# Tail of a fused convolution and two MLPs: four buffers in turn, other instruction orders, the last output product in two parts

**Profile.** The page is one execution under the profiler, slowest core; times in us unless marked ns, Lnnn a source line. Parts: engine busy times, 40 slices in busy tenths (PEclk is TensorE's granted clock), DMA queues, the critical chain, the costliest instruction groups (busy, mean ns, idle before and its releaser), DMA issues.

```text
span 1218.5 us, 18294 instructions
## 1 busy us (share of the span) xinstructions
PE 1182.2 (97%) x5130; PEld 962.6 (79%) x5130; DVE 1164.8 (96%) x1785; ACT 1173.4 (96%) x2233; POOL 1071.5 (88%) x833
## 2 busy tenths in 40 slices
PE   6999999999999999999999999999999999999976
PEld 4777788888888888888888888888888888888754
DVE  6999999999999999999999999999999999998997
ACT  6899999999999999999999999999999999999996
POOL 5879989898998999989898998989989899988774
PEclk9999999999999999999999999999999999999998
DMA  4400000000000000010000000000000000000000
GB/s 134 160 1 10 1 24 1 23 10 18 6 1 24 8 23 1 1 31 1 22 1 22 10 1 23 1 23 10 1 22 1 23 1 14 1 1 14 1 14 13
DMA packets 10021, 21.17 MB, mean 17 GB/s; under 512 B 1600, under 2 KB 1856, under 8 KB 9920
## 3 DMA queue, kind: packets, MB, share of 16 engines
q1 hardware_dynamic: 9632, 20.00, 5.5%
q10 hardware_dynamic: 288, 0.01, 0.0%
HBM read 13.72 MB, written 6.29 MB: 16 GB/s over the span
## 4 chain that ended last, share of the span: by engine, by line
PE 77%; ACT 10%; DVE 6%; issue 5%; POOL 2%; DMA 0%; ACTq 0%; POOLq 0%; DVEq 0%
PE h L283 38%; PE y0b_acc L300 4%; PE y0b_acc L301 4%; PE y0a_acc L295 4%; PE y0a_acc L296 4%; PE y0a_acc L297 4%; PE y1a_acc L295 4%; PE y1a_acc L296 4%; PE y1a_acc L297 4%; PE y1b_acc L301 4%; PE y1b_acc L300 4%; ACT g_hi L465 2%; ACT num L373 2%; ACT rsq L414 1%; ACT sqr L389 1%
## 5 line engine op out<-in xcount | busy, mean ns | idle before, releaser
L410 POOL TENSOR_TENSOR den<-den,sqr 128x512 f32<-128x512 f32 x248 | 357.2, 1440 | 100.7 <-ACT den L384 93.2
L459 POOL TENSOR_TENSOR g_lo<-g,g_hi 128x512 fp32r<-128x512 f32 x255 | 331.2, 1299 | 3.6 <-ACT g_hi L465 3.6
L366 POOL TENSOR_TENSOR g_lo<-r,g_hi 128x512 fp32r<-128x512 f32 x235 | 309.5, 1317 | 4.8 <-ACT g_hi L465 3.2
L400 DVE SCALAR_TENSOR_TENSOR num<-num,coef,h 128x512 f32<-128x512 f32 x256 | 191.4, 748 | 8.9
L395 DVE TENSOR_TENSOR num<-num,h 128x512 f32<-128x512 f32 x256 | 174.8, 683 | 10.9 <-ACT num L373 4.7
L373 ACT ACTIVATE num<-h,coef 128x512 f32<-128x512 f32 x256 | 181.5, 709 | 0.2
L437 DVE SCALAR_TENSOR_TENSOR h<-num,coef,h 128x512 f32<-128x512 f32 x240 | 179.7, 749 | 0.2
L465 ACT ACTIVATE g_hi<-g 128x512 fp32r<-128x512 f32 x256 | 166.5, 650 | 10.6 <-DVE g L444 2.6
L352 DVE SCALAR_TENSOR_TENSOR r<-r,h 128x512 f32<-128x512 f32 x235 | 160.8, 684 | 8.1 <-ACT r L345 7.4
L414 ACT ACTIVATE rsq<-den 128x512 f32<-128x512 f32 x248 | 158.6, 640 | 7.5 <-POOL den L410 4.8
L430 DVE SCALAR_TENSOR_TENSOR den<-den,h 128x512 f32<-128x512 f32 x240 | 163.1, 680 | 0.8 <-ACT h L426 0.4
(11 more groups left out here) (114 smaller groups left out, 2942.5 us busy)
## 6 DMA issues: line engine op xcount, KB each, us to landing
stage_w<-w_pack SPq DMA_DIRECT2D x16, 448.0 KB, 3.4
raw_a<-x_a SPq DMA_DIRECT2D x16, 259.0 KB, 3.3
out<-y_a SPq DMA_DIRECT2D x16, 256.0 KB, 2.7
out<-y_b SPq DMA_DIRECT2D x16, 128.0 KB, 2.4
raw_b<-x_b SPq DMA_DIRECT2D x14, 129.5 KB, 2.7
raw_b<-x_b SPq DMA_DIRECT2D x4, 65.5 KB, 4.2
tap_ab<-taps ACTq DMA_DIRECT2D x1, 7.0 KB, 3.3
coef<-coefs ACTq DMA_DIRECT2D x1, 3.0 KB, 4.3
```

The lines of the kernel that those rows point to most:

```text
L366: eng.tensor_tensor(g1_lo[t % 2][:, :], gated(t)[:, :], f32(g1_hi[t % 2][:, :]), ALU.subtract).then_inc(S["g1lo"], 1)
L400: eng.scalar_tensor_tensor(out=n, in0=n, scalar=a1, in1=h2_of(t), op0=ALU.add, op1=ALU.mult).then_inc(S["num1"], 1)
L410: eng.tensor_tensor(den_of(t), den_of(t), sqr[t % 2][:, :], ALU.add).then_inc(S["den_sum"], 1)
L459: eng.tensor_tensor(g2_lo[t % 2][:, :], g2[t % 2][:, :], f32(g2_hi[t % 2][:, :]), ALU.subtract).then_inc(S["g2lo"], 1)
```

**Starting point.**

| what | value |
| --- | --- |
| median of three runs (lowest, highest) | 1220.9 us (1220.65, 1221.25) |
| the profiled execution: its time, its span | 1220.49 us, 1218.5 us |
| busy share of the span: TensorE, VectorE, ScalarE, GpSimd | 97%, 96%, 96%, 88% |
| granted TensorE clock, mean of the span | 0.995 of full |
| bytes moved | 21.17 MB |

**Task.**

```python
def _attn_ref(x, weight):            # softmax over 7 taps, then a causal convolution, heads of 24 columns
    ...                              # x: 2 x 4096 x 192
def _moe_ref(x, w_in, w_out):        # 8192 tokens, 192 -> 2048 -> 192
    h = x @ w_in
    g = h * np.clip(h + 3.0, 0.0, 6.0) / 6.0
    return g @ w_out
def _moe2_ref(x, w_in, w_out, a, b):
    h = x @ w_in
    h2 = h * h
    h3 = h2 * h
    P = a[0] + a[1] * h + a[2] * h2 + a[3] * h3
    Q = 1.0 + np.abs(b[0]) * np.abs(h) + np.abs(b[1]) * h2
    g = P / (Q + 1e-06)
    return g @ w_out
def reference(**kwargs):             # _moe2_ref(_moe_ref(_attn_ref(...)))
    ...
```

**Patch.**

1. For the last 20 tiles (from tile 236, `DEEP`) the denominators, numerators and squares use four buffers in turn instead of two; the added ones are staging and convolution buffers that are free by then.
2. The tail's order of stages is new, with a table of its own (`TURN`) for the three steps in which the first layer has just ended; there TensorE may make h two tiles ahead. The `den_sum` of the last tile moves from VectorE to GpSimd; its `g2lo` stays on VectorE.
3. After the output products of tiles 251, 252 and 253 TensorE makes three, three and two spare products, whose results nobody reads.
4. The last output product starts its three "hi" passes at `g2hi`, and then does the `y_b` pass of "lo" ahead of the `y_a` pass; `y2b_move` of the last block waits for the `y_b` part alone.
5. `store_y` issues the store of `y_a` first.

```diff
 SPARE = 240
+DEEP = SPARE - 4
+TURN_END = SPARE + 2
 END = {
     "sync": [("store_y", SUM2, 1)],
-    "tensor": [("in2", 0), ("out2", 4)],
-    "scalar": [("x2b_hi", SUM1, 0), ("y1a_out", SUM1, 0), ("sq2", 0), ("rsq2", 1), ("x2a_hi", SUM1, 0),
-             ("y2a_out", SUM2, -1), ("rec2", 1), ("abs2", 0), ("lin2", 0), ("g2hi", 2), ("y2b_move", SUM2, -2)],
-    "vector": [("num2", 1), ("x2b_res", SUM1, 0), ("g2lo", 4), ("num1", 1), ("g_neg", 2), ("y2b_sum", SUM2, -1),
-             ("x2b_lo", SUM1, 0), ("newton", 1), ("den_sum", 0), ("g_first", 1)],
-    "gpsimd": [("x2a_lo", SUM1, 0), ("den_sum", 0), ("g2lo", 2)],
+    "tensor": [("in2", 1), ("out2", 5)],
+    "scalar": [("rsq2", 1), ("x2b_hi", SUM1, 1), ("abs2", 0), ("sq2", 0), ("y1a_out", SUM1, -2), ("rec2", 1),
+             ("y2a_out", SUM2, -1), ("g2hi", 2), ("lin2", 0), ("y2b_move", SUM2, -2), ("x2a_hi", SUM1, -2)],
+    "vector": [("num2", 1), ("g2lo", 3), ("x2b_res", SUM1, 3), ("x2b_lo", SUM1, 5), ("y2b_sum", SUM2, -1),
+             ("g_neg", 2), ("num1", 1), ("newton", 1), ("g_first", 1)],
+    "gpsimd": [("g2lo", 3), ("den_sum", 0), ("x2a_lo", SUM1, 1)],
+}
+TURN = {
+    "sync": [("store_y", SUM2, 1)],
+    "tensor": [("out2", 4), ("in2", -2)],
+    "scalar": [("y1a_out", SUM1, 0), ("x2b_hi", SUM1, -2), ("y2a_out", SUM2, -1), ("x2a_hi", SUM1, 0),
+             ("rsq2", 1), ("abs2", 0), ("sq2", 0), ("rec2", 1), ("y2b_move", SUM2, 0), ("lin2", 0), ("g2hi", 2)],
+    "vector": [("num2", 1), ("num1", 1), ("x2b_res", SUM1, -2), ("x2b_lo", SUM1, -1), ("g_neg", 2), ("g2lo", 3),
+             ("newton", 1), ("y2b_sum", SUM2, -2), ("g_first", 1)],
+    "gpsimd": [("x2a_lo", SUM1, -2), ("den_sum", 0), ("g2lo", 2)],
 }
+KEEP = {4: 3, 3: 3, 2: 2}
...
         def den_of(t):
-            return ((den + r1)[t % 4] if t >= SPARE else den[t % 2])[:, :]
+            return (den[t % 2] if t < DEEP else (den + stage_w)[t % 4])[:, 0:BLK]
+        def num_of(t):
+            return (num[t % 2] if t < DEEP else (num + [conv_a, conv_b])[t % 4])[:, :]
+        def sqr_of(t):
+            return (sqr[t % 2] if t < DEEP else (sqr + [stage_w[2], raw_a[0]])[t % 4])[:, 0:BLK]
+        def wait_buffer(eng, t, used, *others):
+            if t < DEEP + 2:
+                after(eng, S[used], t - 1)
+            elif t < DEEP + 4:
+                for name, count in others:
+                    eng.wait_ge(S[name], count)
+            else:
+                eng.wait_ge(S[used], t - 3)
...
-            eng.wait_ge(S["g2lo"], t + 1)
-            out_product(eng, 1, t, g2_hi[t % 2], g2_lo[t % 2], ("y2a_out", "y2b_sum")) \
-                .then_inc(S["n2_done"], 1)
+            if t < NT - 1:
+                eng.wait_ge(S["g2lo"], t + 1)
+                out_product(eng, 1, t, g2_hi[t % 2], g2_lo[t % 2], ("y2a_out", "y2b_sum")) \
+                    .then_inc(S["n2_done"], 1)
+                for i in range(KEEP.get(NT - 1 - t, 0)):
+                    idle = max(t, NT - H_BANKS)
+                    if i == 0 and idle > t:
+                        eng.wait_ge(S["num1"], idle + 1)
+                        eng.wait_ge(S["abs2"], idle + 1)
+                    eng.matmul(h2_of(idle), wout[1][:, 0:P], win_hi[1][:, 0:BLK], start=True, stop=True)
+                return
+            g_hi, g_lo, c = g2_hi[t % 2], g2_lo[t % 2], (NF - 1) * WO
+            a_hi, b_hl, a_lo = (wout[1][:, c + i:c + i + P] for i in (0, DA, DA + P))
+            eng.wait_ge(S["g2hi"], NT)
+            eng.matmul(ya_acc[1][:, :], a_hi, g_hi[:, :], start=False, stop=False)
+            eng.matmul(ya_acc[1][:, :], a_lo, g_hi[:, :], start=False, stop=False)
+            eng.matmul(yb_acc[1][:, :], b_hl, g_hi[:, :], start=False, stop=False)
+            eng.wait_ge(S["g2lo"], NT)
+            eng.matmul(yb_acc[1][:, :], b_hl, g_lo[:, :], start=False, stop=True).then_inc(S["n2b_done"], 1)
+            eng.matmul(ya_acc[1][:, :], a_hi, g_lo[:, :], start=False, stop=True).then_inc(S["n2_done"], 1)
...
         def den_sum(eng, t):
-            if (t == NT - 1) != (eng is nc.vector):
-                return
             eng.wait_ge(S["abs2"], t + 1)
             eng.wait_ge(S["sq2"], t + 1)
-            if t == NT - 1:
-                eng.wait_ge(S["den_sum"], t)
-            eng.tensor_tensor(den_of(t), den_of(t), sqr[t % 2][:, :], ALU.add).then_inc(S["den_sum"], 1)
+            eng.tensor_tensor(den_of(t), den_of(t), sqr_of(t), ALU.add).then_inc(S["den_sum"], 1)
...
         def y2b_move(eng, k):
-            eng.wait_ge(S["n2_done"], (k + 1) * NF)
+            if k == NB - 1:
+                eng.wait_ge(S["n2b_done"], 1)
+            else:
+                eng.wait_ge(S["n2_done"], (k + 1) * NF)
...
         def store_y(eng, k):
             cols = bass.ds(k // 2 * BLK, BLK)
+            eng.wait_ge(S["y2a_out"], k + 1)
+            eng.dma_start(out[0:DA, k % 2, cols], y_a[1][:, :]).then_inc(d_out_a, 16)
             eng.wait_ge(S["y2b_sum"], k + 1)
             eng.dma_start(out[DA:DA + DB, k % 2, cols], y2_b[:, :]).then_inc(d_out_b, 16)
-            eng.wait_ge(S["y2a_out"], k + 1)
-            eng.dma_start(out[0:DA, k % 2, cols], y_a[1][:, :]).then_inc(d_out_a, 16)
...
-                plan = START if p < START_END else BEGIN if s < 0 else RAMP if p < RAMP_END else MIDDLE if p < END_AT else END
+                plan = START if p < START_END else BEGIN if s < 0 else RAMP if p < RAMP_END else MIDDLE if p < END_AT else TURN if s < TURN_END else END
```

More of the change, by code:

```diff
@@ L242, in build_program @@
                    h2_done lin2 abs2 sq2 num2 num1 den_sum rsq_done rec newton g_first g_done
-                   g2hi g2lo n2_done
+                   g2hi g2lo n2_done n2b_done
                    wi_hi wo_hi w_in_done w_out_done
@@ L371, in lin2 @@
             eng.wait_ge(S["h2_done"], t + 1)
-            after(eng, S["g_first"], t - 1)
-            eng.activation(num[t % 2][:, :], h2_of(t), ACT.Identity, bias=a2, scale=reg_a3) \
+            wait_buffer(eng, t, "g_first", ("cs_a_lo", NB), ("cs_b_lo", NB))
+            eng.activation(num_of(t), h2_of(t), ACT.Identity, bias=a2, scale=reg_a3) \
                .then_inc(S["lin2"], 1)
@@ L377, in abs2 @@
             eng.wait_ge(S["h2_done"], t + 1)
[L378 to L383, removed]
+            wait_buffer(eng, t, "g_done", ("w_in_done", 2 * n_chunks), ("w_out_done", 2 * n_chunks))
             eng.activation(den_of(t), h2_of(t), ACT.Abs, scale=reg_b0).then_inc(S["abs2"], 1)
@@ L387, in sq2 @@
             eng.wait_ge(S["h2_done"], t + 1)
-            after(eng, S["den_sum"], t - 1)
-            eng.activation(sqr[t % 2][:, :], h2_of(t), ACT.Square, scale=reg_b1_root).then_inc(S["sq2"], 1)
+            wait_buffer(eng, t, "den_sum", ("w_in_done", 2 * n_chunks), ("w_out_done", 2 * n_chunks),
+                        ("conv_a_tap", K * NB))
+            eng.activation(sqr_of(t), h2_of(t), ACT.Square, scale=reg_b1_root).then_inc(S["sq2"], 1)
         def num2(eng, t):
@@ L393, in num2 @@
             eng.wait_ge(S["sq2"], t + 1)
-            n = num[t % 2][:, :]
+            n = num_of(t)
             eng.tensor_tensor(n, n, h2_of(t), ALU.mult).then_inc(S["num2"], 1)
@@ L436, in g_first @@
                 eng.wait_ge(S["num1"], t + 1)
-            eng.scalar_tensor_tensor(out=quotient(t), in0=num[t % 2][:, :], scalar=a0, in1=quotient(t),
+            eng.scalar_tensor_tensor(out=quotient(t), in0=num_of(t), scalar=a0, in1=quotient(t),
                                      op0=ALU.add, op1=ALU.mult).then_inc(S["g_first"], 1)
```

**Outcome.** Faster: a run takes 0.51% less time than it did.

The changed kernel takes 1214.83 us (1214.65 to 1214.86, five runs) against 1220.9 us: a ratio of 0.9949, 95% interval 0.9934 to 0.9964, or 6.1 us less. The forecast was 1217.7 us, at most 1219.7 and at least 1215.7. The profiled execution has a span of 1212.8 us against 1218.5.

What follows compares the result with a forecast made beforehand. It took VectorE and ScalarE, both busy 9.9 of 10 us, to bound the tail at 3.25 us a tile; 0.7 (turn) + 0.6 (den_sum) + 1.7 (last products) + 0.2 (store) = 3.2 us gave 1217.7 us, range 1215.7 to 1219.7.

Steps and rivals of the forecast that it cites:

- faster by over 0.2%: Whole kernel: the predicted direction of the measured time, given a chance of 0.67.
- four buffers take no operation away, so the steady part of the tail stays as long as it is: Steady tail: four buffers instead of two leave a tile at 3.25 us, so no gain was counted there.
- the turn: Passage from two layers to one: other orders and deeper buffers win back ScalarE idle time, 0.7 us counted.
- the last products: Drain, last g_lo's end to last matmul's end, 3.28 us: hi passes during g_lo, clock kept by spare products; 1.7 us counted.
- The forecast's one way to slower: Tail: an in-order engine waits once per step, 0.15 us in 16 steps, drain unchanged, low clock; 1223.5 us, chance of slower 0.05.
- the bound: Turn: other orders and deeper buffers win at most what ScalarE idles, about 1 us.
- The last den_sum off VectorE: Drain: VectorE, its last engine up to about 1209 us, loses an operation of 0.68 us; 0.6 us counted.
- 2.3 if the clock held: Last products: with the clock held, hi passes run during g_lo and only two passes follow it; about 2.3 us saved.
- 0.2 us was given to the stores: End of the kernel: the smaller store being last saves 0.2 us.
- the case of a low clock: Last products: tile 254's products end late and only the y_b part's earlier end, 0.4 us, is won.

**Why the prediction was wrong: the tile of the tail was not at its floor.**

The way was right, faster by over 0.2%, but the kernel won 6.1 us (1220.9 to 1214.8) where 3.2 were forecast, and 1214.8 lies below the range.

**The step that failed: "four buffers take no operation away, so the steady part of the tail stays as long as it is".** It was drawn from VectorE and ScalarE being busy for 9.9 of 10 us. The busy share does not tell an engine at its floor from an engine that a loop of waits holds at nearly its floor: records of neighbouring operations overlap by 0.05 to 0.15 us, so a wait of that size inside each tile all but vanishes from the sum. With the tile at 3.25 us both engines showed 9.9 of 10 us, at 3.11 us 10.0. **The main cause of the miss is this: the new orders of the instructions cut the tile from 3.25 to 3.11 us**, 1.39 us over ten steady tiles and, as an estimate, 0.4 us more in the turn; the forecast gave this nothing. (Of all that the change won, the largest part lies elsewhere: of 5.70 us of span 2.49 came from the last products, which were forecast.) The buffers were judged rightly: added alone they left the tile at 3.25 us and the time at 1220.16 us; with two buffers again for numerators and squares the changed kernel took 1214.51 us. What was not looked at was the order. The orders of VectorE and ScalarE put alone into the kernel before gave the tile of 3.11 us but no time (1220.8 us; its turn grew from 30.71 to 31.47 us), so there the turn took back what the shorter tile gave, and in the changed kernel the turn's own table keeps it from doing so (with the old table the turn is 0.90 us longer). What a longer tile costs in the changed kernel is plain: with num1 right behind num2 again it is 3.34 us, and the kernel took 1218.4 us. The forecast's one way to slower was this same mechanism with the other sign, 0.15 us in each of 16 steps (2.4 us, which makes 1223.3 us and not the 1223.5 written).

**What holds the tile.** Each engine runs its queue in order, and waits across engines close loops that must be passed once per tile. The kernel before had two limits of 3.25 us at once, both in its timeline (rows of all other operations left out):

```profile
1195.32 0.75 DVE L400 SCALAR_TENSOR_TENSOR num<-num,coef,h 128x512 f32<-128x512 f32 x1
1195.99 0.68 DVE L444 SCALAR_TENSOR_TENSOR g<-r,y0b_acc 128x512 f32<-128x512 f32 x1
1196.50 0.58 ACT L384 ACTIVATE den<-h 128x512 f32<-128x512 f32 x1
1196.60 0.69 DVE L430 SCALAR_TENSOR_TENSOR den<-den,y0a_acc 128x512 f32<-128x512 f32 x1
1196.97 0.68 ACT L373 ACTIVATE num<-h,coef 128x512 f32<-128x512 f32 x1
1197.16 1.30 POOL L410 TENSOR_TENSOR den<-den,sqr 128x512 f32<-128x512 f32 x1 [0.71 <-ACT den L384]
1197.20 0.75 DVE L437 SCALAR_TENSOR_TENSOR y0a_acc<-num,coef,y0a_acc 128x512 f32<-128x512 f32 x1
1197.54 0.63 ACT L465 ACTIVATE g_hi<-g 128x512 fp32r<-128x512 f32 x1
1197.86 0.68 DVE L395 TENSOR_TENSOR num<-num,h 128x512 f32<-128x512 f32 x1
1198.07 0.60 ACT L389 ACTIVATE sqr<-h 128x512 f32<-128x512 f32 x1
1198.54 0.64 ACT L414 ACTIVATE rsq<-den 128x512 f32<-128x512 f32 x1
1198.57 0.75 DVE L400 SCALAR_TENSOR_TENSOR num<-num,coef,h 128x512 f32<-128x512 f32 x1
1199.21 0.60 ACT L426 ACTIVATE y0b_acc<-rsq 128x512 f32<-128x512 f32 x1
1199.75 0.58 ACT L384 ACTIVATE r<-h 128x512 f32<-128x512 f32 x1
```

One is ScalarE's own queue, abs2, lin2, g2hi, sq2, rsq2, rec2 and the next abs2: 0.47 + 0.57 + 0.53 + 0.47 + 0.67 + 0.54 = 3.25 us; the 0.67 is rec2 behind the rsq2 whose result it reads, where an independent operation follows in 0.54 us. The other is VectorE's queue, five operations started 0.67 + 0.61 + 0.60 + 0.66 + 0.71 us apart; the 0.71 is num1 behind the num2 whose result it reads, where an independent operation follows in 0.59 us. The changed kernel puts g_neg between num2 and num1, and abs2 and sq2 between rsq2 and rec2.

A loop abs2, den_sum, rsq2, rec2, abs2 over ScalarE and GpSimd adds up to the same (0.66 + 1.38 + 0.67 + 0.54 = 3.25 us) and was first taken for the limit in place of ScalarE's queue. But the starts along any closed loop add up to the tile; what tells is whether each of them could come earlier, and here one could: rsq2 starts 0.08 us after den_sum's end, where an rsq2 that waits for den_sum starts 0.03 us after it. This loop had some 0.05 us to spare.

Loops over several engines become the limit in other orders. Moving VectorE's entry alone in the kernel before left 3.25 us a tile, ScalarE's order alone made it 3.34 (through g2hi, lin2, num2, num1 and g_neg), both made it 3.11. In the changed kernel, rec2 right behind rsq2 made it 3.73 us and 1221.8 us in time; lin2 between rsq2 and abs2, with no dependent pair adjacent, 3.66 us and 1221.2 us; in both rsq2 waits for den_sum and starts 0.03 us after its end. So both kinds of limit are shown. At 3.11 us three meet: VectorE's five operations back to back (0.59 to 0.66 us each), ScalarE's six (0.47 to 0.57 us each), and the loop sq2, den_sum, rsq2, abs2, sq2 over GpSimd (0.76 + 1.33 + 0.54 + 0.48 us), whose rsq2 again starts 0.03 us after den_sum's end.

**The turn** from two layers to one. Up to 1 us was allowed, as much as ScalarE idles, and 0.7 counted. The stretch from g_neg of tile 235 to g_neg of tile 243 gave 1.32 us, of which the turn's own table is 0.90 (with the old table in its place the stretch took 0.90 us longer and the kernel 1215.9 us); the bound held for the table. The rest may be the shorter tile, which no run shows.

**The last den_sum off VectorE** was priced at 0.6 us by its own record of 0.68. The distance of g_neg from tile 253 to 254 did lose it: 3.85 us before, 3.11 after, of which 0.60 is den_sum and 0.14 the shorter tile. But g_neg now stands ahead of num1, so one more operation falls between the g_neg of tiles 254 and 255, and 2.03 us became 2.70: together only 0.07 us won. With VectorE's order alone moved in the kernel before, the two distances were 3.85 and 2.70 us. Put back on VectorE in the changed kernel, den_sum cost 2.6 us in the median and 0.4 to 0.6 us in two of seven runs: in the profile of one of the slower ones it ran 1.80 us beside GpSimd's g_lo, and the clock then fell.

**The last products.** 1.7 us was counted, 2.3 if the clock held. It held, and the last g_neg to the last matmul's end shrank by 2.49 us (5.36 to 2.87). The 2.3 us was about right, and the sum took 1.7 for doubt, but the means were not the ones named: without the spare products the changed kernel's stretch is 2.97 us, only 0.10 longer (1215.2 us in time, 0.4 more, hardly beyond the spread between runs). There the clock falls too, but TensorE is then busy without a break from 1203.6 us and is back at 2.4 GHz at 1206.7, before the last tile's products. The split of the last product is worth 0.69 us of the stretch (3.56 us with the product in one part; 0.8 us in time, 1215.7). In the kernel before, the spares alone made the stretch 3.58 us (1219.15 against 1220.88 us in time), and VectorE's order alone, which lets tile 254's products start earlier, 4.04 us. So the spares and the new order replace each other in part; that 2.3 us for a held clock came so close to the 2.49 owes something to luck.

**The end.** 0.2 us was given to the stores; the stretch behind the last matmul shrank by 0.69. With the old order of the stores the kernel took 1215.1 us, 0.2 us more in the medians, which is what the term had but not clear of noise; in that kernel's profile the stretch is 0.48 us longer (4.56 us against 4.08). With the last product in one part it is 4.31 us: 0.23 us are the y_b part finishing ahead of the y_a part, for which the sum gave a saving, 0.4 us, only in the case of a low clock.

Together, won less forecast: 0.6 us for the turn, 1.4 for the steady tiles, 0.8 for the products, 0.5 for the end, -0.5 for den_sum and -0.3 for a later start of the tail, which is chance, give the 2.5 us by which the span's 5.70 exceed the 3.2 forecast.

**What to carry to other kernels.**

A busy share of 99% on an engine is not a proof that its stage is at its floor: follow every engine's queue and every loop over several engines that closes once per tile, and compare each distance of starts with the shortest one seen for such a pair. Their sum proves nothing, since it is the tile for every loop; the limit is the loop in which no distance can shrink. If two loops have the same length, shorten both, or the tile does not move. An operation that only has to happen some time in the tile belongs outside the longest loop. An operation put between a producer and its reader on the same engine hides the reader's wait (0.12 us here), if it does not lengthen such a loop. And a shorter tile need not show in the time if the stretch ahead of it grows with the same change.

**What the runs showed of the hardware.**

- On VectorE a 128x512 operation that reads the result of the one just before it started 0.71 to 0.73 us after it, an independent one 0.59 to 0.60 us (both behind num2). On ScalarE rec2 started 0.66 to 0.67 us after the rsq2 that it reads, abs2 0.52 to 0.54 us after an rsq2. The Trainium skill, in "VectorE: DVE Perf Modes", section "The DRAIN you can't avoid", has chained operations cost the same with and without semaphores between them; here the later operation waits for the earlier one's result, and where the two differ, the measured 0.12 us decides for this case.
- A VectorE tensor_tensor with both inputs in SBUF took 0.68 us with GpSimd idle and 1.80 us beside a GpSimd tensor_tensor of 1.27 us, whose end it outlived by 0.55. The other can lose as well: with both orders alone in the kernel before, GpSimd's g_lo took 1.84 us beside the same den_sum on VectorE, which took 0.69. VectorE's other operations of the tail, each of which reads PSUM, ran beside GpSimd at 0.68 to 0.75 us. The Trainium skill, in "SBUF — State Buffer", section "Terms", says that the two engines arbitrate for one pair of ports and that the loser blocks for the whole instruction; these traces agree: beside an operation of 1.27 us VectorE's took 1.12 us longer, beside one of 0.69 us GpSimd's took 0.57 us longer.
- A low clock need not cost anything. In the changed kernel TensorE waited 2.46 us at 1161.6 us for the block's y2a_out and then ran at the 1.2 GHz level from 1164.7 to 1167.7 us (mean granted clock 0.83 from 1160 to 1170 us). Eight matmuls started 0.43 us apart there, and in that time neither VectorE nor ScalarE waited for TensorE.
